# Expert stage: first slots turned where they were gathered, the first two by halves into banks of their own, and two output buffers

## The chip, the cores and the metric

The kernel runs on one core of one Trainium2 chip. The metric is device time in microseconds of one execution. Before the change the median of three runs is 669.02 us (668.96 to 669.10).

The engines in this text: TensorE (PE; its weight loads are listed apart as PEld), VectorE (DVE), ScalarE (ACT), GpSimd (POOL) and SyncE (SP). PEq, SPq and so on are the sequencers that issue for them.

## The reference, cut to what matters

Three layers follow one another in fp32: windowed attention, a mixture of four attention experts, and a layer of eight feed-forward experts. The change lies in the third. For each of 2304 tokens one expert is chosen; a gate can keep the expert of the token before. The token's row goes through that expert's two matrices and is scaled by its probability:

```python
B, S, D, E, F = (4, 576, 512, 8, 1024)
for b in range(B):
    prev_e = -1
    for s in range(S):
        fresh_e = int(np.argmax(logits[b, s]))
        if s == 0 or local_gate[b, s] < 0.5:
            e = fresh_e
        else:
            e = prev_e if prev_e >= 0 else fresh_e
        prev_e = e
        ...
        h = np.maximum(x[b, s] @ w1[e], 0.0)
        out[b, s] = p[e] * (h @ w2[e])
```

## The kernel before, in words

All engines run programs written out by hand in one block and meet by semaphores. The first two layers take the time up to about 345 us. Then tokens are sorted by expert (`dve_route` and its products on PE), and the expert stage begins near 364 us.

**Slots.** Each expert's tokens are cut into slots of 64 tokens; a slot has one expert. With these inputs 41 slots are used of 43 possible. Three experts' weights stand in buffers from the start (`NBUF = 3`); SP loads the weights of a later expert into a buffer that came free (`load_next`, L462 to L474), two loads of 2 MB each, once the output of the last slot that used it is done. For slots that free nothing SP issues the same two instructions, which then move nothing. The first expert has three slots, so the first load that moves data follows output(2).

**One slot, step by step.** The names below are used from here on.

- gather(s), POOL, L635: two indirect DMAs bring the slot's rows from DRAM into `x_all` (a buffer of four slots inside `qT`), 128 columns each, called the two halves. Semaphore `x_gathered`.
- copy_x(s), ACT, L1810: copies the slot's 256 columns into `x_slot`. Slot 0 is not copied.
- turn_x(s), DVE, L2445 (slot 0: L2456): transposes `x_slot` in blocks of 32 into `xT`. Semaphore `xT_moved`.
- fix_w1, ACT and DVE, half each, L1514 and L1870: copy the slot's first weights from their buffer into a fixed place (`w1_fix`, in `raw_all`). fix_w2 does it for the second weights (`w2_fix`, in `stage_b`). Slot 0 reads its buffers directly.
- hidden(s), PE, L1342: 64 matmuls into banks `ps[0]` and `ps[1]`. It announces its halves in `h_done`.
- relu(s), ACT, L1816: empties both banks into `hid`. Semaphore `h_moved`.
- turn_hid(s), DVE, L2449: transposes `hid` into `hidT`.
- output(s), PE, L1360: 64 matmuls into `ps[5]`; `ff_half` and `ff_done` tell of its middle and end.
- move_out(s), DVE, L2453: scales the result into the output buffer `y_slot` (in `sm`).
- store(s), POOL, L648: an indirect DMA writes the buffer to `out`. Semaphore `out_stored`.

**Order.** PE runs hidden(0), hidden(1), output(0), hidden(2), output(1), and then in a loop hidden(s), output(s - 1). hidden(s) waits for xT, for both halves of fix_w1 and, from slot 1 on, for relu of the slot before, since all slots use the same two banks. output(s) waits for turn_hid(s), for fix_w2 and for move_out(s - 1).

DVE's order at the start: turn slot 0, fix_w1 of slot 1, a few small tables (`dve_route_late`, L2356 to L2362), turn_x(1), turn_hid(0), fix_w1 of slot 2, turn_x(2), fix_w2 of slot 1, the counts (`dve_route_counts`, L2386 to L2395, which tell SP, ACT and PE how many slots and loads there are: `table_ready`), `p_slot`, move_out(0), turn_hid(1), the row indices of the stores (`dve_route_rows`, L2418 to L2429: `index_ready`), fix_w1 and turn_x of slot 3. Then the loop over s: fix_w2, wait for store(s - 1), move_out(s), turn_hid(s + 1), fix_w1 and turn_x of slot s + 2.

ACT's order at the start: copy_x(1), fix_w1 of slot 1, copy_x(2), relu(0), fix_w1 of slot 2, relu(1), fix_w2 of slot 1. Then per slot copy_x, relu, fix_w1, fix_w2. ACT's copy_x(3) also waits for SP's first two issues, whether they move data or not.

POOL gathers the first four slots, and then goes on with gather(s + 4) and store(s) by turns. Each gather waits until the one before it has landed, and until the slot of `x_all` is free. store(0) waits for the row indices.

## Time and profile before

| | before |
|---|---|
| median of 3 runs | 669.02 us |
| profiled execution, its own time | 669.38 us |
| span of the profiled execution | 667.5 us |
| around the span (669.38 - 667.5) | 1.88 us |
| mean granted TensorE clock | 0.997 |
| busy share of the span: PE, DVE, ACT, POOL | 97%, 60%, 59%, 33% |
| hidden passes from slot 1 on (L1342), output passes from slot 1 on (L1360) | 18%, 17% of the chain of waits |
| weights loaded in the expert stage | 2 MB per matrix, 4 MB per expert |

The time of a run is measured outside the profile; the span runs from the first to the last recorded instruction of one profiled execution. The chain of waits follows the work back from the last instruction; its shares say on which engine the end depended. In a timeline a row gives the start and the length in us, the engine, the line, the operation and its tiles, how many instructions are merged in it, and in square brackets how long the engine was idle before it and what released it. A pass of PE is shown as 3.66 us long, up to the end of its last matmul, but the next pass begins 3.45 us after it began: that is the pace of the passes. Tile names are those of the memory that is reused: `qT` holds gathered and turned rows, `kT` holds `hid` and `hidT`, `raw_all` and `stage_b` hold the weights in use, `sm` the output buffer.

### The profile page before, as it was taken

How to read it: one execution, taken by the hardware profiler on the slowest of the kernel's cores; microseconds unless marked ns; L12 is line 12 of the kernel's file. 1: busy time of each engine (PE TensorE's matmuls, PEld its weight loads, DVE VectorE, ACT ScalarE, POOL GpSimd, SP SyncE). 2: the span in 40 equal slices, each digit the busy share in tenths (PEclk: the TensorE clock that was granted, in tenths of full speed). 3: DMA queues.
4: the chain of work that ended last, by engine and by line, in shares of the span. 5: the costliest groups of instructions: out<-in, count | busy, mean ns of one | idle time of the engine just before them, and what ended most of it. 6: DMA issues, size and time to landing. Idle time of an engine off the chain costs nothing.

```text
span 667.5 us, 23282 instructions
## 1 busy us (share of the span) xinstructions
PE 648.3 (97%) x8569; PEld 480.8 (72%) x8569; DVE 403.7 (60%) x1049; ACT 396.7 (59%) x940; POOL 222.2 (33%) x225
## 2 busy tenths in 40 slices
PE   8999999999999999999998799999999999999997
PEld 7988777787777876776575467777777766777774
DVE  5844897259971698615658475555555546555552
ACT  4854687247872488623540256666667656667663
POOL 4410001000000000100004545766656556666573
PEclk9999999999999999999999899999999999999999
DMA  8794127421282311500017108351441771110110
GB/s 183 168 228 108 42 53 203 116 64 38 48 234 75 72 28 43 164 1 17 24 40 274 32 30 281 112 211 43 142 176 41 278 287 39 39 39 29 35 42 24
DMA packets 87527, 68.46 MB, mean 103 GB/s; under 512 B 70184, under 2 KB 70716, under 8 KB 87472
## 3 DMA queue, kind: packets, MB, share of 16 engines
q1 hardware_dynamic: 79136, 44.73, 24.0%
q0 software_dynamic: 8336, 23.01, 10.3%
q8 instruction: 32, 0.52, 0.3%
q14 instruction: 23, 0.19, 0.1%
HBM read 196.63 MB, written 10.35 MB: 310 GB/s over the span
## 4 chain that ended last, share of the span: by engine, by line
PE 87%; DMA 6%; DVE 3%; issue 2%; POOL 1%; ACT 0%; DVEq 0%; SPq 0%; POOLq 0%; ACTq 0%
PE bank L1360 18%; PE bank L1342 17%; PE bank L834 10%; PE bank L830 5%; PE bank L755 5%; PE bank L929 5%; PE bank L913 4%; PE bank L795 4%; PE bank L884 4%; PE bank L855 3%; DMA out_dram<-sm,idx_out 3%; PE bank L768 3%; PE bank L726 2%; DMA w_all<-in_moe_w_dram 2%; PE bank L733 2%
## 5 line engine op out<-in xcount | busy, mean ns | idle before, releaser
L1342 PE MATMUL bank<-raw_all,qT 128*32 128x256 f32 x2560 | 148.2, 382 | 3.5 <-ACT kT L1816 3.4
L1360 PE MATMUL bank<-stage_b,kT 128*32 128x256 f32 x2496 | 142.9, 379 | 3.3 <-DVE sm L2453 3.3
L635 POOL DMA_INDIRECT qT<-mixture_rows,idx x86 | 130.6, 1518 | 45.6 <-issue 21.6
L1342 PEld LDWEIGHTS bank<-raw_all,qT 128*32 128x32 f32 x2560 | 101.2, 111 | 42.5 <-issue 4.9
L1360 PEld LDWEIGHTS bank<-stage_b,kT 128*32 128x32 f32 x2496 | 97.9, 110 | 40.9 <-DVE sm L2453 4.6
L1514 ACT COPY stage_b<-w_all 128x2048 f32 x39 | 74.2, 1902 | 33.5 <-PE bank L1360 33.5
L1514 ACT COPY raw_all<-w_sb 128x2048 f32 x40 | 76.2, 1904 | 11.4 <-PE bank L1342 5.8
L648 POOL DMA_INDIRECT out_dram<-sm,idx_out x43 | 56.9, 1323 | 75.8 <-DVE sm L2453 41.6
L1870 DVE COPY stage_b<-w_all 128x2048 f32 x39 | 47.9, 1228 | 44.1 <-PE bank L1360 44.1
L1870 DVE COPY raw_all<-w_sb 128x2048 f32 x40 | 49.1, 1227 | 35.5 <-ACT qT L1810 31.1
L834 PE MATMUL bank<-stage_b,w_all 128*128 128x288 f32 x256 | 68.5, 413 | 0.1
L612 POOL COPY stage_b<-w_sb 128x576 f32<-128x576 f32 x8 | 5.5, 694 | 179.2 <-PE bank L834 132.5
L1525 ACT ACTIVATE pr<-sm,negmax_a 96x80 f32<-96x80 f32 (+1 forms) x168 | 59.7, 359 | 0.7 <-DVE negmax_a L1897 0.6
L834 PEld LDWEIGHTS bank<-stage_b,w_all 128*128 128x128 f32 x256 | 46.5, 190 | 12.3 <-issue 1.0
L1816 ACT ACTIVATE kT<-bank 128x512 f32<-128x512 f32 x41 | 24.5, 597 | 49.3 <-PE bank L1342 43.0
L1514 ACT COPY w_sb<-bank 128x256 f32<-128x256 f32 (+5 forms) x93 | 37.9, 422 | 26.0 <-PE bank L884 24.5
L2453 DVE TENSOR_SCALAR sm<-bank,p_slot 128x256 f32<-128x256 f32 x41 | 19.8, 484 | 43.8 <-DMA out_dram<-sm,idx_out 23.8
L755 PE MATMUL bank<-kT,qT 128*96 128x80 f32 (+1 forms) x336 | 41.6, 260 | 0.0
L755 PEld LDWEIGHTS bank<-kT,qT 128*96 128x96 f32 (+1 forms) x336 | 38.1, 177 | 3.8 <-issue 2.3
L589 POOL DMA_DIRECT2D w_sb<-in_moe_w_dram x12 | 6.5, 541 | 102.6 <-PE bank L929 74.1
L830 PE MATMUL bank<-w_all,stage_b 128*128 128x260 f32 (+1 forms) x192 | 38.9, 388 | 0.0
L929 PE MATMUL bank<-w_all,OT 128*128 128x512 f32 (+1 forms) x96 | 34.8, 530 | 0.2
(239 smaller groups left out, 988.4 us busy)
## 6 DMA issues: line engine op xcount, KB each, us to landing
w_sb<-in_moe_w_dram SPq DMA_DIRECT2D x38, 2048.0 KB
w_all<-in_moe_w_dram SPq DMA_DIRECT2D x38, 2048.0 KB
w_sb<-in_moe_w_dram POOLq DMA_DIRECT2D x12, 512.0 KB, 4.8
w_all<-in_moe_w_dram POOLq DMA_DIRECT2D x12, 512.0 KB, 4.9
mixture_rows<-y_sb SPq DMA_DIRECT2D x16, 256.0 KB, 2.2
raw_all<-in_q_dram SPq DMA_DIRECT2D x28, 144.0 KB
raw_all<-in_k_dram SPq DMA_DIRECT2D x28, 144.0 KB
v_dil<-in_v_dram SPq DMA_DIRECT2D x42, 80.0 KB, 3.7
```

Of the source, the lines that this page charges most:

```text
L635: pool.indirect_dma_start(out=x_all[:, s % XBUF, u * P:(u + 1) * P], out_offset=None, in_=pieces_of_rows, in_offset=bass.IndirectOffsetOnA ...
L648: pool.indirect_dma_start(out=halves, out_offset=bass.IndirectOffsetOnAxis(ap=idx_out[:, s:s + 1], axis=0), in_=y_slot if s + 1 < SLOTS el ...
L755: last = pe.matmul(scores_bank(b, G)[0:M, m * nk:(m + 1) * nk], qT[s][:, blk * M:(blk + 1) * M], kT[s][:, k0:k0 + nk], start=True, stop=True)
L795: last = pe.matmul(OA[h * DH:(h + 1) * DH, m * nq:(m + 1) * nq], vt[:, h, :], pt[G % 2][0:nk, m * M + h * nq:m * M + (h + 1) * nq], start= ...
L830: last = pe.matmul(to[r:r + TILE[x], 0:VW], XT[:, c, T0[x]:T0[x] + TILE[x]], wv_sb[:, c, :], start=(c == 0), stop=(c == NC - 1))
L834: last = pe.matmul(to[:, 0:PCOLS], w[:, c, x * P:(x + 1) * P], XT[:, c, half * PCOLS:(half + 1) * PCOLS], start=(c == 0), stop=(c == NC - 1))
L929: last = pe.matmul(X[r:r + nq, 0:k * P].rearrange("x (c b l) -> x c b l", c=k, b=NC), OT[:, p, T0[t]:T0[t] + nq], by_piece[:, c0:c0 + k], ...
L1342: last = pe.matmul(ps[u][j * UNIT:(j + 1) * UNIT, 0:F // PIECES_X].rearrange("x (b l) -> x b l", b=NF), x[:, (u * NC + c) * UNIT:(u * NC + ...
L1360: last = pe.matmul(y[j * UNIT:(j + 1) * UNIT, 0:DW], x[:, (u * NF + n) * UNIT:(u * NF + n + 1) * UNIT], w[:, n, h * DW:(h + 1) * DW], star ...
L1514: return nc.scalar.copy(o, i)
L1525: last = nc.scalar.activation(pr4[G % 4][0:M, m * nk:(m + 1) * nk], sm4[G % 4][0:M, m * nk:(m + 1) * nk], ACT.Exp, bias=negmax[G % 4][0:M, ...
L1870: return nc.vector.tensor_copy(o, i)
```

## The change

**Halves with banks of their own.** Slots 0 and 1 (`EARLY = 2`) have a semaphore for each of their two gathered halves (`x_early`). DVE turns each half straight from `x_all` when it lands; ACT's copies of slots 1 and 2 go, and slot 2 is turned from `x_all` as a whole. hidden(0) and hidden(1) run all matmuls of the first half and then those of the second, each behind its own wait; slot 0 uses banks `ps[6]` and `ps[7]`, so hidden(1) no longer waits for relu(0). `xT_moved` counts halves for these two slots (`turned`). The first six gather DMAs are issued without a wait.

**Two output buffers.** `y_all` has two buffers in `sm[0]`, and the last slot's `y_last` moves to `sm[1]`. Each buffer has its semaphore in `out_stored`; move_out(s) waits for store(s - 2), by counts that `y_free` works out with shifts. The loop of DVE starts one slot later for that, with slots 1 and 2 written out ahead of it.

**Order.** On DVE the counts come behind `p_slot`; the row indices come behind fix_w1 and turn_x of slot 3. On ACT relu(1) comes ahead of fix_w1 of slot 2, and fix_w2 of slot 1 no longer waits for output(0).

Three places show it as the instruction streams have it. On DVE, from the last step of the tables to the turning of hid(0), before (`tab` are tables, `qT` the gathered and turned rows, `raw_all` the fixed weights):

```order
L2337 CAST tab_i<-tab 1x44 [waits route_step]
L2456 STREAM_TRANSPOSE qT<-qT 128x256 [waits x_first,buffers_ready]
L1769 TENSOR_LOAD tab_i
L1769 ISA x2
L1870 ISA [waits ffw_first]
L1870 COPY raw_all<-w_sb 128x2048
...
L2362 CAST tab_i<-tab 1x44 [waits route_step]
L2445 STREAM_TRANSPOSE qT<-qT 128x256 [waits x_copied,route_step]
...
L2449 STREAM_TRANSPOSE kT<-kT 128x512 [waits h_moved]
```

and now:

```order
L2355 CAST tab_i<-tab 1x44 [waits route_step]
L2474 STREAM_TRANSPOSE qT<-qT 128x128 [waits x_early0,buffers_ready]
L2474 STREAM_TRANSPOSE qT<-qT 128x128 [waits x_early1]
L1792 TENSOR_LOAD tab_i
L1792 ISA x2
L1888 ISA [waits ffw_first]
L1888 COPY raw_all<-w_sb 128x2048
L2474 STREAM_TRANSPOSE qT<-qT 128x128 [waits x_early2]
L2474 STREAM_TRANSPOSE qT<-qT 128x128 [waits x_early3]
...
L2467 STREAM_TRANSPOSE kT<-kT 128x512 [waits h_moved]
```

The turning of slot 1 moved from behind the late tables and ACT's copy to right behind fix_w1, in halves that wait for the gather alone.

On PE, the first two passes with what follows them, before (`w_sb` are the weight buffers, `raw_all` the fixed weights, `w_all` and `kT` are the second weights and `hidT`):

```order
L1342 MATMUL bank<-w_sb,qT 32x256 [waits xT_moved,ffw_first]
L1342 MATMUL bank<-w_sb,qT 32x256 x31
L1342 MATMUL bank<-raw_all,qT 32x256 [waits h_moved,w1_fixed0,xT_moved,ffw_first]
L1342 MATMUL bank<-raw_all,qT 32x256 x15
L1342 MATMUL bank<-raw_all,qT 32x256 [waits w1_fixed1]
L1342 MATMUL bank<-raw_all,qT 32x256 x15
L1360 MATMUL bank<-w_all,kT 32x256 [waits hidT_moved]
```

and now:

```order
L1351 MATMUL bank<-w_sb,qT 32x256 [waits xT_moved,ffw_first]
L1351 MATMUL bank<-w_sb,qT 32x256 x15
L1351 MATMUL bank<-w_sb,qT 32x256 [waits xT_moved]
L1351 MATMUL bank<-w_sb,qT 32x256 x15
L1351 MATMUL bank<-raw_all,qT 32x256 [waits w1_fixed0,xT_moved,ffw_first]
L1351 MATMUL bank<-raw_all,qT 32x256 x7
L1351 MATMUL bank<-raw_all,qT 32x256 [waits w1_fixed1]
L1351 MATMUL bank<-raw_all,qT 32x256 x7
L1351 MATMUL bank<-raw_all,qT 32x256 [waits xT_moved]
L1351 MATMUL bank<-raw_all,qT 32x256 x15
L1383 MATMUL bank<-w_all,kT 32x256 [waits hidT_moved]
```

The second pass no longer waits for h_moved (relu), and each pass has a wait for its second half of x in the middle.

On DVE again, around the row indices (`heads_out`, `idx_out`; `sm` is the output buffer), before:

```order
L2453 TENSOR_SCALAR sm<-bank,p_slot 128x256 [waits ff_done,p_moved]
L2449 STREAM_TRANSPOSE kT<-kT 128x512 [waits h_moved]
L2412 TENSOR_SCALAR heads_out<-bank,c_half 128x43 [waits route_product]
L2412 TENSOR_SCALAR heads_out<-bank 128x43 [waits route_step]
...
L2429 CAST idx_out<-heads_out 128x43 [waits route_step]
...
L1870 ISA [waits h_done0,x_copied]
L1870 COPY raw_all<-w_sb 128x2048
L2445 STREAM_TRANSPOSE qT<-qT 128x256 [waits h_done1]
```

and now:

```order
L2471 TENSOR_SCALAR sm<-bank,p_slot 128x256 [waits ff_done,p_moved,table_ready]
L2467 STREAM_TRANSPOSE kT<-kT 128x512 [waits h_moved]
...
L1888 ISA [waits h_done0,x_copied]
L1888 COPY raw_all<-w_sb 128x2048
L2463 STREAM_TRANSPOSE qT<-qT 128x256 [waits h_done1]
L2430 TENSOR_SCALAR heads_out<-bank,c_half 128x43 [waits route_product]
L2430 TENSOR_SCALAR heads_out<-bank 128x43 [waits route_step]
...
L2447 CAST idx_out<-heads_out 128x43 [waits route_step]
```

The row indices (ten small instructions, of which the first two and the last stand here) came right behind the turning of hid(1) before; now fix_w1 and turn_x of slot 3 come ahead of them.

The diff, cut to its core:

```diff
-        y_slot, y_last = sm[0][:, 0:DW], sm[0][:, DW:2 * DW]
+        y_all, y_last = carve(sm[0], 0, 2, DW), sm[1][:, 0:DW]
...
+        x_early = [sem(f"x_early{i}") for i in range(2 * EARLY)]
...
+        out_stored = [sem(f"out_stored{i}") for i in range(2)]
...
+        def turned(s):
+
+            return 2 * min(s, EARLY - 1) + 2 if isinstance(s, int) and s < EARLY else s + EARLY + 1
...
             def gather(s):
-                if s >= 2:
-                    pool.wait_ge(x_gathered, 32 * (s - 1))
-                if s >= XBUF:
-                    pool.wait_ge(x_copied, s - XBUF + 1)
+                if s > EARLY:
+                    pool.wait_ge(x_gathered, 32 * (s - EARLY))
+                if s >= XBUF + NBUF:
+                    pool.wait_ge(x_copied, s - XBUF - NBUF + 1)
+                elif s >= XBUF:
+                    pool.wait_ge(xT_moved, turned(s - XBUF))
                 for u in range(2):
                     pool.indirect_dma_start(out=x_all[:, s % XBUF, u * P:(u + 1) * P], out_offset=None, in_=pieces_of_rows,
                                             in_offset=bass.IndirectOffsetOnAxis(ap=idx[:, s, u:u + 1], axis=0)
-                                            ).then_inc(x_first if s == 0 else x_gathered, 16)
+                                            ).then_inc(x_early[2 * s + u] if s < EARLY else x_gathered, 16)
...
+                                        in_=y_all[:, s % 2] if s + 1 < SLOTS else y_last, in_offset=None,
+                                        bounds_check=2 * B * S - 1, oob_is_err=False).then_inc(out_stored[s % 2], 16)
...
             def hidden(s, w):
+                early = isinstance(s, int) and s < EARLY
                 if isinstance(s, int):
                     pe.wait_ge(ffw_first, PIECES * 16)
-                pe.wait_ge(xT_moved, s + 1)
-                if w is w1_fix:
+                if not early:
+                    pe.wait_ge(xT_moved, turned(s))
                     pe.wait_ge(h_moved, s)
                 x = xT[0 if w is w1_fix else 1]
+                h = ps[0:2] if w is w1_fix else ps[6:8]
+
+                def unit(u, c):
+                    by_piece = w[:, c, :].rearrange("x (b j l) -> x j b l", b=NF, j=PIECES_X)
+                    for j in range(PIECES_X):
+                        last = pe.matmul(h[u][j * UNIT:(j + 1) * UNIT, 0:F // PIECES_X].rearrange("x (b l) -> x b l", b=NF),
+                                         x[:, (u * NC + c) * UNIT:(u * NC + c + 1) * UNIT], by_piece[:, j],
+                                         start=(c == 0), stop=(c == NC - 1))
+                    if u == 1 and c % 2 == 1:
+                        last.then_inc(h_done[c // 2], 1)
+
+                if early:
+                    for u in range(2):
+                        pe.wait_ge(xT_moved, turned(s) - 1 + u)
+                        for c in range(NC):
+                            if w is w1_fix and u == 0 and c % 2 == 0:
+                                pe.wait_ge(w1_fixed[c // 2], s)
+                            unit(u, c)
+                    return
                 for c in range(NC):
-                    if w is w1_fix and c % 2 == 0:
+                    if c % 2 == 0:
                         pe.wait_ge(w1_fixed[c // 2], s)
-                    by_piece = w[:, c, :].rearrange("x (b j l) -> x j b l", b=NF, j=PIECES_X)
                     for u in range(2):
-                        for j in range(PIECES_X):
-                            last = pe.matmul(ps[u][j * UNIT:(j + 1) * UNIT, 0:F // PIECES_X].rearrange("x (b l) -> x b l", b=NF),
-                                             x[:, (u * NC + c) * UNIT:(u * NC + c + 1) * UNIT], by_piece[:, j],
-                                             start=(c == 0), stop=(c == NC - 1))
-                    if c % 2 == 1:
-                        last.then_inc(h_done[c // 2], 1)
+                        unit(u, c)
...
-                act.wait_ge(x_gathered, 32 * s)
-                act.wait_ge(xT_moved, s)
+                act.wait_ge(x_gathered, 32 * (s - EARLY + 1))
+                if not (isinstance(s, int) and s == NBUF):
+                    act.wait_ge(xT_moved, turned(s - 1))
...
-            act.wait_ge(xT_moved, 1)
-            act.sem_inc(x_copied, 1)
-            copy_x(1)
             act.wait_ge(buffers_ready, 1)
             buf = buffer_of(act, 1)
             act.wait_ge(ffw_first, PIECES * 16 * 2)
             fix_w1(act_copy, buf, 1)
-            copy_x(2)
-            relu(0)
+            relu(0, bank[3])
             buf = buffer_of(act, 2)
             act.wait_ge(ffw_first, PIECES * 16 * 3)
-            act.wait_ge(h_done[1], 2)
+            relu(1)
             fix_w1(act_copy, buf, 1)
             buf = buffer_of(act, 1)
-            relu(1)
-            act.wait_ge(ff_done, 1)
             fix_w2(act_copy, buf, 1)
...
+            def turn_piece(x, s, u):
+                nc.vector.transpose(x[:, u * P:(u + 1) * P], x_all[:, s, u * P:(u + 1) * P]).then_inc(xT_moved, 1)
+
+            for u in range(2):
+                dve.wait_ge(x_early[u], 16)
+                turn_piece(xT[1], 0, u)
             buf = buffer_of(dve, 1)
             dve.wait_ge(ffw_first, PIECES * 16 * 2)
             fix_w1(dve_copy, buf, 0)
+            for u in range(2):
+                dve.wait_ge(x_early[2 + u], 16)
+                turn_piece(xT[0], 1, u)
             dve_route_late(dve)
-            dve.wait_ge(x_copied, 2)
-            turn_x(1)
             buf = buffer_of(dve, 2)
             turn_hid(0)
             dve.wait_ge(ffw_first, PIECES * 16 * 3)
             dve.wait_ge(h_done[0], 2)
             fix_w1(dve_copy, buf, 0)
             buf = buffer_of(dve, 1)
-            dve.wait_ge(x_copied, 3)
+            dve.wait_ge(x_gathered, 32)
             dve.wait_ge(h_done[1], 2)
-            turn_x(2)
+            nc.vector.transpose(xT[0], x_all[:, 2]).then_inc(xT_moved, 1)
             fix_w2(dve_copy, buf, 0)
-            dve_route_counts(dve)
             dve.wait_ge(route_product, 9)
             nc.vector.tensor_copy(p_slot[:, :], ps[3][:, 0:SLOTS]).then_inc(p_moved, 1)
+            dve_route_counts(dve)
...
                 buf = buffer_of(dve, s + 1)
-                dve.wait_ge(x_copied, s + 2)
+                dve.wait_ge(x_copied, s - NBUF + 2)
                 dve.wait_ge(h_done[0], s + 1)
...
-            move_out(0, y_slot, ff_moved)
+            move_out(0, y_all[:, 0], ff_moved)
             turn_hid(1)
+            next_slot(2)
             dve_route_rows(dve)
-            next_slot(NBUF - 1)
-            end2 = last_slot(dve, 2)
-            with dve.Fori(NBUF - 2, end2) as s:
+            for s in range(1, 3):
                 buf = buffer_of(dve, s + 1)
                 dve.wait_ge(ff_half, s + 1)
                 fix_w2(dve_copy, buf, 0)
-                dve.wait_ge(out_stored, 16 * s)
+                if s == 2:
+                    dve.wait_ge(out_stored[0], 16)
                 dve.wait_ge(ff_done, s + 1)
-                move_out(s, y_slot, ff_moved)
+                move_out(s, y_all[:, s % 2], ff_moved)
                 turn_hid(s + 1)
                 next_slot(s + 2)
-            end1 = last_slot(dve, 1)
+
+            def y_free(s, before):
+
+                dve.wait_ge(out_stored[0], 16 * (s >> 1))
+                dve.wait_ge(out_stored[1], 16 * (before >> 1))
+                return y_all[:, bass.ds(s % 2, 1)].rearrange("x o d -> x (o d)")
+
+            end3 = last_slot(dve, 3)
...
+            with dve.Fori(2, end3) as before:
+                s = before + 1
+                buf = buffer_of(dve, s + 1)
+                dve.wait_ge(ff_half, s + 1)
+                fix_w2(dve_copy, buf, 0)
+                y = y_free(s, before)
+                dve.wait_ge(ff_done, s + 1)
+                move_out(s, y, ff_moved)
+                turn_hid(s + 1)
+                next_slot(s + 2)
```

## Rows read from the trace of the kernel before

**Rows 1.** The page, part 1: busy us, share of the span, instructions.

```profile
PE 648.3 (97%) x8569; PEld 480.8 (72%) x8569; DVE 403.7 (60%) x1049; ACT 396.7 (59%) x940; POOL 222.2 (33%) x225
```

**Rows 2.** Windows: stretch, length, busy us per engine, PE clock, DMA share, GB/s.

```profile
396.85:400.30 3.45, 3.45 (x64) 2.52 (x68) 2.74 (x3) 2.44 (x2) 3.02 (x2) 1.00 0.17 57
376.60:381.70 5.10, 5.10 (x64) 3.42 (x68) 1.71 (x2) 0.00 (x0) 2.75 (x3) 0.67 0.10 29
```

**Rows 3.** Timeline, 364 to 382: start, us, engine, line, operation, tiles, [idle, releaser].

```profile
364.37 1.61 POOL L635 DMA_INDIRECT qT<-mixture_rows,idx  x1 [7.44 <-DVE idx L2323]
366.28 0.97 POOL L635 DMA_INDIRECT qT<-mixture_rows,idx  x1 [0.30 <-issue]
...
367.03 1.10 PE L1269 MATMUL bank<-causal,ident 128*128 128x512 f32 x2
...
368.94 0.45 DVE L2456 STREAM_TRANSPOSE qT<-qT 128x256 f32<-128x256 f32 x1 [1.37 <-DMA qT<-mixture_rows,idx]
...
369.53 3.66 PE L1342 MATMUL bank<-w_sb,qT 128*32 128x256 f32 x64 [1.40 <-DVE qT L2456]
370.02 1.23 DVE L1870 COPY raw_all<-w_sb 128x2048 f32 x1 [0.63 <-issue]
...
371.31 0.41 ACT L1810 COPY qT<-qT 128x256 f32<-128x256 f32 x1 [4.59 <-DMA qT<-mixture_rows,idx]
...
372.61 0.45 DVE L2445 STREAM_TRANSPOSE qT<-qT 128x256 f32<-128x256 f32 x1
...
376.59 5.35 PE L1342 MATMUL bank<-raw_all,qT 128*32 128x256 f32 x64 [3.40 <-ACT kT L1816]
```

**Rows 4.** Timeline, 383 to 397, the same columns.

```profile
383.54 0.18 DVE L2378 TENSOR_SCALAR tab<-tab 1x44 f32<-1x44 f32 x1
...
385.55 1.90 ACT L1514 COPY stage_b<-w_all 128x2048 f32 x1 [0.99 <-PE bank L1360]
...
386.24 0.16 DVE L2395 CAST tab_i<-tab 1x5 int32<-1x5 f32 x1
...
387.70 0.28 DVE L2412 TENSOR_SCALAR heads_out<-bank,c_half 128x43 f32<-128x43 f32 x1
...
389.75 0.14 SPq L469 DMA_DIRECT2D w_sb<-in_moe_w_dram  x1
389.86 0.18 DVE L2429 CAST idx_out<-heads_out 128x43 int32<-128x43 f32 x1
...
390.17 0.40 ACT L1810 COPY qT<-qT 128x256 f32<-128x256 f32 x1 [2.72 <-DMA w_all<-in_moe_w_dram]
...
390.91 2.79 POOL L648 DMA_INDIRECT out_dram<-sm,idx_out  x1 [7.17 <-ACT qT L1810]
...
395.65 0.48 DVE L2453 TENSOR_SCALAR sm<-bank,p_slot 128x256 f32<-128x256 f32 x1 [2.07 <-DMA out_dram<-sm,idx_out]
...
396.85 3.66 PE L1360 MATMUL bank<-stage_b,kT 128*32 128x256 f32 x64 [0.84 <-DVE sm L2453]
```

**Rows 5.** Timeline, 534 to 552, the same columns.

```profile
534.54 2.04 POOL L648 DMA_INDIRECT out_dram<-sm,idx_out  x1 [0.82 <-ACT qT L1810]
...
542.13 0.48 DVE L2453 TENSOR_SCALAR sm<-bank,p_slot 128x256 f32<-128x256 f32 x1 [3.60 <-DMA out_dram<-sm,idx_out]
...
543.34 3.66 PE L1360 MATMUL bank<-stage_b,kT 128*32 128x256 f32 x64 [1.02 <-DVE sm L2453]
...
551.85 3.66 PE L1360 MATMUL bank<-stage_b,kT 128*32 128x256 f32 x64 [1.40 <-DVE sm L2453]
```

**Rows 6.** Weight loads and gathers: timeline of SP and POOL; 519.13 from the chain.

```profile
400.94 0.41 SPq L469 DMA_DIRECT2D w_sb<-in_moe_w_dram  x1
...
519.13 13.65 DMA w_all<-in_moe_w_dram
...
523.02 1.82 POOL L635 DMA_INDIRECT qT<-mixture_rows,idx  x1 [0.30 <-issue]
...
530.53 1.94 POOL L635 DMA_INDIRECT qT<-mixture_rows,idx  x1 [0.85 <-DMA qT<-mixture_rows,idx]
```

More of the change, by code:

```diff
@@ L60 @@
 XBUF = 4
+EARLY = 2
 TPW = (B * S) // SLOT
@@ L1807, in copy_x, with relu @@
                     x = x_all[:, bass.ds(s % XBUF, 1)].rearrange("x o d -> x (o d)")
[L1808 to L1809 removed]
+                act.wait_ge(x_gathered, 32 * (s - EARLY + 1))
+                if not (isinstance(s, int) and s == NBUF):
+                    act.wait_ge(xT_moved, turned(s - 1))
                 nc.scalar.copy(x_slot, x).then_inc(x_copied, 1)
[L1812 removed]
+            def relu(s, h=bank[0]):
                 act.wait_ge(h_done[1], s + 1)
@@ L1863, in _ @@
             used = slots_used(act)
-            act.wait_ge(x_copied, used)
+            act.wait_ge(xT_moved, turned(used) - 1)
             with act.Fori(used, SLOTS):
@@ L2504, in _ @@
             fix_w2(dve_copy, buf, 0)
-            dve.wait_ge(out_stored, 16 * end2)
+            y = y_free(end2, end3)
             dve.wait_ge(ff_done, end1)
-            move_out(end2, y_slot, ff_moved)
+            move_out(end2, y, ff_moved)
             turn_hid(end1)
@@ L2513, in _ @@
             turn_hid(end, hidT_last)
-            dve.wait_ge(out_stored, 16 * end1)
+            y = y_free(end1, end2)
             dve.wait_ge(ff_done, end)
-            move_out(end1, y_slot, voids_free)
+            move_out(end1, y, voids_free)
             used = slots_used(dve)
```

26 lines of the change are left out of this document (11 added, 15 removed).

## The prediction

> **What bounds the kernel now.** I read the page's busy line first, then the chain of waits and the timelines of the places where the chain leaves TensorE. TensorE (PE) is busy 97% of the span [rows 1], so time can only come out of its gaps or out of passes at a low clock. In the expert stage a pass (64 matmuls, one `hidden` or one `output`) takes 3.45 us at granted clock 1.00 [rows 2], and from 400 us on the chain is almost nothing but such passes. It leaves PE at two places.
>
> The first is the start, from 368 to 397 us. PE ends its filler matmuls at 367.03 + 1.10 = 368.13, waits 1.40 for slot 0's turned rows, runs hidden(0), then waits 3.40, to 376.59, until ScalarE's (ACT's) relu(0) has emptied the one pair of banks [rows 3]. After that gap the clock is 0.67 and hidden(1) takes 5.10 instead of 3.45 [rows 2]. Later it waits 0.84 before output(2) at 396.85, because VectorE (DVE) stood 2.07 for the first store out of the one output buffer [rows 4]. From 368.13 to 396.85 are 28.7 us for six passes (hidden 0 to 3, output 0 and 1), which at 3.45 need 20.7: 8.0 us are lost.
>
> The second is at 542 to 552 us, under weight loads: DVE waits 3.60 for a store, and PE idles 1.02 and 1.40 [rows 5].
>
> **The start, step by step.** One gather lands 368.94 - 366.28 = 2.66 after its issue begins; the first one's issue is 1.61 - 0.97 = 0.64 longer, so its half is there at 364.37 + 0.64 + 2.66 = 367.7 [rows 3]. Turning 256 columns takes 0.45; for 128 the bounds are 0.22 and 0.45, I take 0.3: 368.0, so PE starts when its filler ends, at 368.15 instead of 369.53. The second half is turned at 369.25, wanted at 368.15 + 1.73 = 369.9. The extra instruction of each pair costs DVE 0.15 and hides there. hidden(0) ends at 371.6.
>
> hidden(1) wants DVE's half of its weights (370.02 + 1.23 = 371.25, nothing before it moves), ACT's half (1.90, as its copy at 385.55 [rows 4]; it no longer stands behind the copy at 371.31, and can begin when the tables are there, before 369) and slot 1's two halves, in the buffer by 371.31 [rows 3]: turned at 371.55 and 371.85. It needs no emptied banks. So it follows at about 371.65, without the 3.40 gap and without the low clock.
>
> From there PE runs if DVE keeps up: output(0) from 375.1, hidden(2) from 378.55, output(1) from 382.0 to 385.45. DVE by the durations of [rows 3, 4]: the late tables end at 371.85 + 1.4 = 373.25 (before from 371.25 to 372.61), a register load of 0.6 and the turn of hid(0) at 0.7 make it 374.6, the weights of slot 2 375.9, its turn 376.35, the second weights 377.6, p_slot 0.2, the counts 386.24 + 0.16 - 383.54 = 2.86, hence 380.65; then move_out(0) and the turn of hid(1), 396.85 - 395.65 = 1.20: 381.9 against 382.0. This fits by 0.1 only; each 0.1 late is 0.1 lost.
>
> hidden(3) hangs on the counts: from their end at 386.40 to SyncE's (SP's) first issue at 389.75 are 3.35, to ACT's copy at 390.17 another 0.42 [rows 4]. So the copy starts at 380.65 + 3.77 = 384.4, and copy, hand-over, DVE's weights and turn (0.40 + 0.15 + 1.23 + 0.45) give 386.6: PE waits 1.1. Then the row indices, now behind this turn, 389.86 + 0.18 - 387.70 = 2.34: 388.85; a register load (0.63 before 370.02 [rows 3]), weights 1.23, and 1.20 again: output(2) starts at 391.9, after a second wait of about 1.6. Before it started at 396.85: **5.0 us gained**, and of the 8.0 lost 3.0 remain. move_out(1) waits for no store now, so the 2.07 is gone, and what is late instead is the row indices.
>
> **The middle.** With two buffers move_out waits for the store two slots back. The store issued at 534.54 let DVE go at 542.13, 7.6 later [rows 5]; two slots are 13.8. Both gaps close: **2.42 gained**. The other stores never held PE.
>
> **What becomes late: the gathers under the first weight load.** PE moves by 5.0, but GpSimd (POOL) only by about 1.2, since its first store waits for the row indices (end 388.85 against 390.04) and gather(5) is queued behind that store, store(1) behind gather(5), gather(6) behind store(1). The first real load follows output(2): SP issues it at 391.9 + 3.45 + 0.64 = 396.0. The 0.64 is 400.94 against the pass end at 400.30 [rows 2, 6]. gather(6)'s second half issues near 400.2. That is some 3.6 behind the issue of the load's second half, 0.6 after the first. A gather begun at 523.02, 3.9 behind such an issue at 519.13, let its successor go only at 530.53, 7.5 later [rows 6]: gather(6) lands at 407.7. ACT's copy must start 2.3 (0.40 + 0.15 + 1.23 + 0.45 + 0.05) ahead of the pass; hidden(6) is due at 391.9 + 5 x 3.45 = 409.15, so the copy at 406.85: **0.8 lost**. Bounds: 0 if the gather lands as in a quiet stretch (2.66), 3.4 if gather(5) is caught as well (below). In later loads gathers are a slot further ahead, and nothing waits.
>
> In the rows an issue by POOL takes 0.97 with DVE at small work, 1.82 beside a DVE copy (523.02) and 2.79 across two (390.91) [rows 3, 4, 6]. The Trainium skill, SBUF — State Buffer, section "SBUF: two separate sides", says that while VectorE copies fp32 within SBUF, GpSimd cannot write the descriptors of its DMAs; by that rule the denser DVE of the new start holds POOL up, which speaks against the change. The rows agree in size.
>
> The register work for the alternating buffer lies before the wait for the pass in every slot and costs nothing. Its cover: DVE's move_out and turn (1.20) have 3.45 to be done in. The last slots move nothing.
>
> **Sum.** -5.0 - 2.4 + 0.8 = -6.6 on the profiled execution: span 667.5 to 660.9, with its 1.88 around it 662.8. The profiled execution, 669.38, stands 0.36 above the median of 669.02, so **662.4 us**.
>
> **Rivals.**
> - *gather(5) is caught by the load too.* Behind store(0) (issue at 389.7, 1.0 to 2.8 long) its two halves issue from about 391.5, each 0.97 to 1.82: the second between 392.8 and 396. If it falls past the load's start at 396.0, it lands 7.5 later, at 403.5 at worst; hidden(5), due at 402.25, comes 2.4 to 3.5 late and gather(6) adds up to 1.4. For it speak the 2.79, against it that most combinations end by 395. Time: 662.4 + 2 to 3.5, some 665.
> - *The clock falls at the two waits left (1.1 and 1.6 within 7 us).* One pass at 0.67 costs 5.10 - 3.45 = 1.65: 664.1. It fell after 3.40 idle, not after 1.40 [rows 2, 3, 5].
> - *The start gains little*, as DVE, now with the turning of whole slots, sets the pace: the middle's 2.4 and at most 2 more, 665 to 666.6. For it: the margin of 0.1 before output(1). Against: the removed waits (1.40, 3.40, 2.07) are not DVE's work.
> - *Slower than before: gather(5) lands only when the whole load has.* The load's second half alone takes 13.65 [rows 6]; landing at 410 puts hidden(5) at 412.3, 10 late: 662.4 - 0.8 + 10 = 671.6. It decides from a landing past 407.4. Against: no gather row shows more than about 7.5. By the Trainium skill, DMA: Bandwidth & Descriptors, section "Queues, rings and completion order", the DMA engines take turns between queues packet by packet, so a small gather would not wait out a large load; the 7.5 agrees with that.
>
> **How the numbers follow.** Forecast 0.62 (its own range 660.7 to 663.4: no late gather and shorter waits, or 1 us more), gather(5) caught 0.15, clock 0.08, little gain at the start 0.08, slower 0.03; the rest, 0.04, is a loss somewhere that cancels the gain to within 0.2%. A difference under 0.2% (1.3 us) cannot be told from none here. Faster 0.93, same 0.04, slower 0.03. The range 660.7 to 665.6 takes in the forecast, the clock and most of the two cases near 665.
>
> **What would show it.** In the changed profile: hidden(0) at 368.2 with no idle before it; no idle of PE up to the end of output(1) near 385.5 and clock 1.00 throughout; then about 1.1 ahead of hidden(3), released by DVE's turn, and 1.6 ahead of output(2) at 391.9; no wait of DVE for out_dram that PE feels, none near 530 to 550; under the first load (396 to 410) a wait of ACT's copy for a gather, and one gap of PE below 1.5. Wrong would be: a clock under 1.00 after 370, PE waiting for the turn of hid(1) by more than 0.5, or a gap over 2 us under the first load.

## The result, and the profile after

The changed kernel takes 663.06 us (median of four runs; three lie between 661.34 and 663.13, a fourth, disturbed, took 971.77 and is left out of the ratio) against 668.99 us for the kernel before: ratio 0.9882, 95% interval 0.9857 to 0.9907. The two medians divide to 0.9911, a little outside that interval; the repeat below, six runs against 23, gives a ratio of 0.9889. Forecast were 662.4 us and 660.7 to 665.6. The profiled execution took 663.13 us, its span is 661.3.

Part 1 of the page of the changed kernel, in answer to [rows 1]:

```profile
PE 648.2 (98%) x8569; PEld 479.1 (72%) x8569; DVE 403.5 (61%) x1051; ACT 395.9 (60%) x938; POOL 217.4 (33%) x225
```

The work of each engine is the same within 5 us; PE's gaps became shorter. In the chain of waits the hidden passes and the output passes now have 20% each; before, the hidden passes (L1342) had 17% and the output passes (L1360) 18%, so the table on the kernel before has these two the wrong way round. PE's timeline at the start of the expert stage (start, us, engine, line, operation, tiles, idle time before and its releaser), in answer to [rows 3, 4]:

```profile
369.31 1.10 PE L1278 MATMUL bank<-causal,ident 128*128 128x512 f32 x2
370.35 3.66 PE L1351 MATMUL bank<-w_sb,qT 128*32 128x256 f32 x64
373.82 3.64 PE L1351 MATMUL bank<-raw_all,qT 128*32 128x256 f32 x64
377.28 3.64 PE L1383 MATMUL bank<-w_all,kT 128*32 128x256 f32 x64
380.73 3.64 PE L1351 MATMUL bank<-raw_all,qT 128*32 128x256 f32 x64
384.18 3.64 PE L1383 MATMUL bank<-stage_b,kT 128*32 128x256 f32 x64
388.36 3.66 PE L1351 MATMUL bank<-raw_all,qT 128*32 128x256 f32 x64 [0.54 <-DVE qT L2463]
393.48 3.66 PE L1383 MATMUL bank<-stage_b,kT 128*32 128x256 f32 x64 [1.46 <-DVE kT L2467]
```

Hidden(0) follows the filler without idle time, hidden(1) follows hidden(0); the 1.40 and the 3.40 of [rows 3] are gone. Two waits are left, ahead of hidden(3) and of output(2), at the places that the prediction named; it gave 1.1 and 1.6 for what became 0.54 and 1.46. The windows (length, busy us of PE, PEld, DVE, ACT, POOL, then the granted clock) show that neither lowers the clock, where [rows 2] had 0.67:

```profile
373.82:388.36 14.54, 14.00 (x260) 8.20 (x255) 10.14 (x27) 6.96 (x7) 6.65 (x6) 1.00 0.11 30
388.36:393.48 5.12, 3.66 (x64) 2.00 (x65) 4.24 (x14) 2.61 (x3) 1.84 (x1) 1.00 0.01 3
393.48:400.39 6.91, 6.91 (x129) 5.04 (x133) 4.06 (x6) 4.80 (x4) 5.66 (x4) 1.00 0.37 82
```

What sets the two waits stands in the timeline of DVE, SP and ACT:

```profile
382.25 0.16 DVE L2413 CAST tab_i<-tab 1x6 int32<-1x6 f32 x1
...
385.77 0.14 SPq L474 DMA_DIRECT2D w_sb<-in_moe_w_dram  x1
...
386.18 0.41 ACT L1834 COPY qT<-qT 128x256 f32<-128x256 f32 x1 [4.42 <-DMA w_all<-in_moe_w_dram]
386.73 1.23 DVE L1888 COPY raw_all<-w_sb 128x2048 f32 x1 [3.18 <-ACT qT L1834]
387.87 0.44 DVE L2463 STREAM_TRANSPOSE qT<-qT 128x256 f32<-128x256 f32 x1
388.23 0.28 DVE L2430 TENSOR_SCALAR heads_out<-bank,c_half 128x43 f32<-128x43 f32 x1
...
390.39 0.18 DVE L2447 CAST idx_out<-heads_out 128x43 int32<-128x43 f32 x1
391.14 1.23 DVE L1888 COPY stage_b<-w_all 128x2048 f32 x1 [0.57 <-issue]
```

The counts end at 382.41. SP's first issue comes 3.36 later and copy_x(3) 0.41 after that, and DVE stands idle for 3.18 us in front of fix_w1(3), with the row indices queued behind it.

In the middle, where PE idled 1.02 and 1.40 [rows 5], all passes follow at their pace:

```profile
541.97 3.66 PE L1351 MATMUL bank<-raw_all,qT 128*32 128x256 f32 x64
545.43 3.66 PE L1383 MATMUL bank<-stage_b,kT 128*32 128x256 f32 x64
548.88 3.66 PE L1351 MATMUL bank<-raw_all,qT 128*32 128x256 f32 x64
```

### The profile page after: what moved, and what is told of

The parts are those of the page before. It is cut to its first block, busy times and chain, and to the rows that moved or that the text cites. A ratio compares the mean times of both kernels' runs of the same rounds, so it can differ in the third digit from the quotient of the medians.

```text
span 661.3 us, 23265 instructions
## 1 busy us (share of the span) xinstructions
PE 648.2 (98%) x8569; PEld 479.1 (72%) x8569; DVE 403.5 (61%) x1051; ACT 395.9 (60%) x938; POOL 217.4 (33%) x225
## 4 chain that ended last, share of the span: by engine, by line
PE 94%; DVE 3%; issue 1%; POOL 0%; SPq 0%; DVEq 0%; ACT 0%; POOLq 0%; DMA 0%
PE bank L1351 20%; PE bank L1383 20%; PE bank L843 10%; PE bank L839 6%; PE bank L764 5%; PE bank L938 5%; PE bank L922 4%; PE bank L804 4%; PE bank L893 4%; PE bank L864 3%; PE bank L777 3%; PE bank L735 2%; PE bank L742 2%; PE bank L731 2%; PE bank L869 1%; PE bank L957 1%
## 5 line engine op out<-in xcount | busy, mean ns | idle before, releaser
L642 POOL DMA_INDIRECT qT<-mixture_rows,idx x86 | 132.8, 1544 | 54.3 <-issue 22.4
L1351 PE MATMUL bank<-raw_all,qT 128*32 128x256 f32 x2560 | 146.5, 379 | 0.5 <-DVE qT L2463 0.5
L1351 PEld LDWEIGHTS bank<-raw_all,qT 128*32 128x32 f32 x2560 | 99.4, 110 | 39.5 <-DVE qT L2463 1.0
L655 POOL DMA_INDIRECT out_dram<-sm,idx_out x43 | 49.7, 1156 | 63.5 <-DVE sm L2471 45.2
L2471 DVE TENSOR_SCALAR sm<-bank,p_slot 128x256 f32 (+1 forms) x41 | 19.8, 484 | 27.9 <-PE bank L1383 24.1
```

What stands on the lines that cost most here:

```text
L642: pool.indirect_dma_start(out=x_all[:, s % XBUF, u * P:(u + 1) * P], out_offset=None, in_=pieces_of_rows, in_offset=bass.IndirectOffsetOnA ...
L655: pool.indirect_dma_start(out=halves, out_offset=bass.IndirectOffsetOnAxis(ap=idx_out[:, s:s + 1], axis=0), in_=y_all[:, s % 2] if s + 1 < ...
L1351: last = pe.matmul(h[u][j * UNIT:(j + 1) * UNIT, 0:F // PIECES_X].rearrange("x (b l) -> x b l", b=NF), x[:, (u * NC + c) * UNIT:(u * NC + ...
```

## The experiments

Every run is measured the same way. The filler's end is where the expert stage could begin on PE. From there to the start of output(2) are six passes (the *start*), from output(2) to the last pass 75 more (the *rest*). At 3.453 us a pass the least possible is 20.7 and 259.0. A ratio is against the kernel before, timed beside the kernel on the same chip; the two kernels before with one run have none.

| kernel | filler's end | start | rest | sum | median us | ratio, 95% interval |
|---|---|---|---|---|---|---|
| before | 368.13 | 28.72 | 262.05 | 290.77 | 669.02 | |
| before, again | 370.53 | 28.66 | 261.43 | 290.09 | 671.10 (one run) | |
| before, third | 369.64 | 30.17 | 259.72 | 289.89 | 670.01 (one run) | |
| changed | 370.41 | 23.07 | 259.00 | 282.07 | 663.06 | 0.9882 [0.9857, 0.9907] |
| changed, again | 368.91 | 23.11 | 259.00 | 282.11 | 662.21 | 0.9889 [0.9861, 0.9918] |
| buffers alone | 370.41 | 27.66 | 259.00 | 286.66 | 667.31 | 0.9949 [0.9924, 0.9974] |
| early slots alone | 370.38 | 25.51 | 263.53 | 289.04 | 669.96 | 0.9997 [0.9975, 1.0018] |
| slots 0, 1 whole | 369.37 | 24.51 | 258.99 | 283.50 | 663.64 | 0.9904 [0.9871, 0.9937] |
| one bank pair | 370.89 | 24.04 | 258.99 | 283.03 | 664.05 | 0.9910 [0.9879, 0.9941] |
| both of these | 369.20 | 25.77 | 259.00 | 284.77 | 664.56 | 0.9918 [0.9885, 0.9950] |
| rows first | 369.60 | 21.42 | 259.00 | 280.42 | 660.24 | 0.9858 [0.9829, 0.9887] |
| rows first, again | 370.33 | 21.46 | 259.00 | 280.46 | 661.46 | 0.9868 [0.9842, 0.9894] |
| slot 3 direct | 370.38 | 20.68 | 259.00 | 279.68 | 660.57 | 0.9852 [0.9825, 0.9879] |
| slot 3 direct, again | 370.25 | 20.68 | 259.00 | 279.68 | 659.48 | 0.9849 [0.9822, 0.9876] |

**The changed kernel again**, unchanged.

> The changed kernel once more, beside the kernel before. Theory (the expert stage gained 8.7 us in the first profile: 5.65 from the end of the filler to output(2), 3.04 from there to the last passes; 2.28 were lost ahead of it, where nothing was changed, 1.5 of them at a granted clock of 0.56 to 0.58 between 348 and 352 us): the loss ahead of the stage belongs to the execution, so the profile may show the stage's 8.7 again with or without the low clock at 348 to 352; the time is 661 to 663.5. Rival (the loss ahead of the stage is the price of the change): the same 2.3 us in every profile of the changed kernel, and none in any kernel with the old expert stage.

The sum is the same within 0.04; the filler's end lies 1.5 earlier. The stage repeats, what comes ahead of it varies.

**The two buffers alone**, in the kernel before.

```diff
-        y_slot, y_last = sm[0][:, 0:DW], sm[0][:, DW:2 * DW]
+        y_all, y_last = carve(sm[0], 0, 2, DW), sm[1][:, 0:DW]
...
+        out_stored = [sem(f"out_stored{i}") for i in range(2)]
...
```

> The kernel before with two output buffers and nothing else of the change. Theory (the buffers close both gaps under the weight loads, 3.0 us from pass to pass, and at the start free move_out(1) from its 2.07 behind store(0), worth 1.0 at PE, where hidden(3) ends): 4.0 us faster than before, some 665. Rival (the middle's gaps were a matter of the loads' timing, which the start moves): at most 1 us faster.

PE of this kernel in the start:

```profile
371.66 3.66 PE L1343 MATMUL bank<-w_sb,qT 128*32 128x256 f32 x64 [1.25 <-DVE qT L2457]
378.88 5.29 PE L1343 MATMUL bank<-raw_all,qT 128*32 128x256 f32 x64 [3.56 <-ACT kT L1817]
383.99 3.64 PE L1361 MATMUL bank<-w_all,kT 128*32 128x256 f32 x64
```

The waits for slot 0 and for relu(0) and the pass at low clock (383.99 - 378.88 = 5.11) are there as before; the wait ahead of output(2) and the whole loss of the rest are gone. 4.11 gained against the first profile of before, 4.0 were expected; against the other two profiles of before it is 3.43 and 3.23.

**The early slots alone**: the changed kernel, but move_out(s) waits for store(s - 1), as with one buffer.

```diff
                 fix_w2(dve_copy, buf, 0)
+                dve.wait_ge(out_stored[0], 16)
                 if s == 2:
-                    dve.wait_ge(out_stored[0], 16)
+                    dve.wait_ge(out_stored[1], 16)
...
-                dve.wait_ge(out_stored[0], 16 * (s >> 1))
-                dve.wait_ge(out_stored[1], 16 * (before >> 1))
+                dve.wait_ge(out_stored[0], 16 * (after >> 1))
+                dve.wait_ge(out_stored[1], 16 * (s >> 1))
```

> The changed kernel with move_out(s) waiting for store(s - 1), as with one output buffer; all else as changed. Theory (move_out(1) must then wait for store(0), which begins near 391.4 behind the row indices and lands 4.3 later, so output(2) starts 3.4 later than now, and the middle's 3.0 come back): 6.4 us slower than the changed kernel, about as fast as the kernel before (669), some 2 us below it at best. Rival (the start's gain is the halves' and the banks'): 3.0 slower than the changed kernel, 666.

PE and DVE of this kernel at output(2), and PE in the middle:

```profile
394.69 0.48 DVE L2471 TENSOR_SCALAR sm<-bank,p_slot 128x256 f32<-128x256 f32 x1 [2.36 <-DMA out_dram<-sm,idx_out]
395.89 5.07 PE L1383 MATMUL bank<-stage_b,kT 128*32 128x256 f32 x64 [3.91 <-DVE kT L2467]
...
544.20 3.66 PE L1383 MATMUL bank<-stage_b,kT 128*32 128x256 f32 x64 [1.65 <-DVE sm L2471]
...
552.37 3.66 PE L1383 MATMUL bank<-stage_b,kT 128*32 128x256 f32 x64 [1.06 <-DVE sm L2471]
```

6.97 of the 8.70 are lost, though the whole early part is in. For the passes, which come earlier, the row indices are late in the changed order; store(0) stands behind them, and with one buffer's wait output(2) waits for that store: 3.91 idle, and its own pass at a low clock (0.70 in that window). Each part alone gains 4.11 and 1.73, together 8.70; by the ratios the buffers alone gain 0.5%, the early slots alone nothing, both together 1.1 to 1.2%. So the second buffer takes away a wait that the earlier passes would run into. How much of that wait is the order of the row indices was not tried with one buffer's wait.

**Slots 0 and 1 turned whole.**

```diff
-                turn_piece(xT[1], 0, u)
+            nc.vector.transpose(xT[1], x_all[:, 0]).then_inc(xT_moved, 2)
...
```

Slot 1 is changed in the same way.

> The changed kernel with one thing undone: the rows of slots 0 and 1 are turned whole, after both halves of their gather, not by halves. Theory: TensorE has only two idle times left in the start (0.53 and 1.46 us), both set by VectorE's chain to the counts and the row indices; turning by halves only lets the first pass begin earlier, and what it gains there is given back at these two waits. Expected: filler's end to the last pass 282.1 us as in the changed kernel, within 0.3. Rival: the halves carry what they save at the first pass, about 1.2 us; then 283.3.

My theory fell. The two waits are the same to 0.01, and all is 1.43 later. DVE's timeline shows why:

```profile
370.15 0.45 DVE L2478 STREAM_TRANSPOSE qT<-qT 128x256 f32<-128x256 f32 x1 [1.35 <-DMA qT<-mixture_rows,idx]
...
377.24 1.23 DVE L1888 COPY raw_all<-w_sb 128x2048 f32 x1 [1.33 <-PE bank L1351]
...
387.12 1.23 DVE L1888 COPY raw_all<-w_sb 128x2048 f32 x1 [3.18 <-ACT qT L1834]
```

DVE's chain to the counts is no clock of its own: fix_w1(2) waits for hidden(1) to release the fixed weights, so a later first pass shifts the counts, the waits behind them and the end by the same amount. Here it begins 3.04 after hidden(1) did (374.20). In the changed kernel it is 3.03 (376.85 and 373.82): there DVE comes to the copy just as the weights are released, so no idle time shows the tie.

**Hidden(0) and hidden(1) in one pair of banks.**

```diff
-                h = ps[0:2] if w is w1_fix else ps[6:8]
+                h = ps[0:2]
+                if early and s == 1:
+                    pe.wait_ge(h_moved, 1)
...
-            relu(0, bank[3])
+            relu(0)
```

> The changed kernel with one thing undone: hidden(0) and hidden(1) share one pair of PSUM banks again, so hidden(1) waits for relu(0). Theory: the old wait of 3.40 was long because ACT copied rows ahead of relu(0); these copies are gone, so hidden(1) waits only some 0.9 us, the granted clock stays at 1.00, VectorE's chain shifts by some 0.7, and the two later waits take up the rest: filler's end to the last pass 282.8, 0.7 above the changed kernel. Rival: the banks are what the start's gain rests on: the 3.4 us wait and the pass at low clock (1.65) come back, 287.

PE of this kernel:

```profile
370.84 3.66 PE L1353 MATMUL bank<-w_sb,qT 128*32 128x256 f32 x64
375.25 3.66 PE L1353 MATMUL bank<-raw_all,qT 128*32 128x256 f32 x64 [0.75 <-ACT kT L1842]
378.70 3.66 PE L1385 MATMUL bank<-w_all,kT 128*32 128x256 f32 x64
```

The theory holds on what matters: 0.75 instead of 3.40, and the clock stays up. The cost is 0.96, not 0.7, since the later waits take up nothing here either. Banks of their own are worth 1.0, halves 1.4. The 3.40 went for another reason, which ACT's timeline of the kernel before shows:

```profile
375.44 0.40 ACT L1810 COPY qT<-qT 128x256 f32<-128x256 f32 x1 [1.34 <-DMA qT<-mixture_rows,idx]
375.75 0.59 ACT L1816 ACTIVATE kT<-bank 128x512 f32<-128x512 f32 x1
```

Hidden(0) had ended at 373.19, but relu(0), at 375.75, stood in ACT's order behind copy_x(2), and that waited until 375.44 for its gather. Without the copies relu(0) begins at 374.56 here, 0.06 after hidden(0)'s end. The copies were not tried by themselves.

**Both undone.**

> The changed kernel with both undone: slots 0 and 1 turned whole, hidden(0) and hidden(1) in one pair of PSUM banks; two output buffers and the counts from shifts stay. Theory: VectorE's chain now shifts by more than the two waits can take up: hidden(1) some 2.2 us later, the counts 1.9 later: filler's end to the last pass 284.0, 1.9 above the changed kernel, more than the two alone together (0 and 0.7). Rival: the two costs add, 282.8.

2.70 above the changed kernel; the two alone make 1.43 + 0.96 = 2.39. They add, with 0.3 more in the wait ahead of hidden(3) (0.84 instead of 0.54). Neither number expected was right, as both rested on the waits taking something up. The starts now part the gain of 5.65: from before to the buffers alone 28.72 - 27.66 = 1.06, from there to this kernel (copies gone, new orders, not parted from each other) 1.89, from this to the changed kernel (halves and banks) 2.70.

**The row indices ahead of slot 3**, into DVE's idle 3.18.

```diff
-            next_slot(2)
             dve_route_rows(dve)
+            next_slot(2)
```

> The changed kernel with one part of the change undone: on VectorE the row indices come ahead of the weights and the turn of slot 3 again. Theory (what is left at the start is VectorE's order: it idles 3.18 us for ScalarE's copy of slot 3 and only then works out the row indices, 2.3 us, ahead of move_out(1)): the indices fall into the 3.18, hidden(3) starts as before, output(2) follows it without its wait of 1.46, the first store comes 4.4 us earlier: 1.5 us faster than the changed kernel. Rival (the order does not matter, output(2) waits for ScalarE or the weights): no difference within 0.3 us.

PE and DVE of this kernel:

```profile
384.81 0.19 DVE L2447 CAST idx_out<-heads_out 128x43 int32<-128x43 f32 x1
385.90 1.23 DVE L1888 COPY raw_all<-w_sb 128x2048 f32 x1 [0.91 <-ACT qT L1834]
387.54 3.66 PE L1351 MATMUL bank<-raw_all,qT 128*32 128x256 f32 x64 [0.54 <-DVE qT L2463]
391.02 3.64 PE L1383 MATMUL bank<-stage_b,kT 128*32 128x256 f32 x64
```

The wait ahead of output(2) is gone: 1.65 gained over the changed kernel, and the repeat gives the same within 0.05. The wait ahead of hidden(3) stays, as it is ACT's copy behind SP's issue that sets it.

**Slot 3 turned straight from the gathered rows.**

```diff
...
-                dve.wait_ge(x_copied, s - NBUF + 2)
+                if isinstance(s, int) and s == 2:
+                    dve.wait_ge(x_gathered, 64)
+                else:
+                    dve.wait_ge(x_copied, s - NBUF + 2)
...
+                    nc.vector.transpose(xT[0], x_all[:, 3]).then_inc(xT_moved, 1)
...
```

ACT's copy_x(3) goes, and with it the wait for SP's first two issues that DVE's fix_w1(3) stood behind. That wait guards slot 3's weights where an expert has no tokens, so this kernel serves to measure and does not replace the other.

> The changed kernel with VectorE turning slot 3 straight from the gathered rows as it does for slots 0 and 1, so that its chain does not stand behind ACT's copy of slot 3's rows, and the guard for an expert without tokens left out. Theory: VectorE's 3.18 us idle ahead of the weights' sums of slot 3 is what makes the row indices late, and its place in the order is all that TensorE's two waits (0.53 and 1.46) hang on: both go, filler's end to the last pass 282.1 - 2.0 = 280.1, some 0.4 us faster than the kernel in which the row indices are made ahead of slot 3. Rival: the order of the row indices is all there is, the wait of 0.53 ahead of hidden(3) is set by the weights' landing or another engine: 280.4 to 280.6, no faster than that kernel.

Windows of the start in this kernel:

```profile
370.31:396.00 25.69, 25.69 (x477) 15.54 (x480) 20.28 (x47) 14.94 (x12) 16.86 (x13) 1.00 0.13 36
```

PE is busy in all of it. Both waits are gone, start and rest are at their least, and nothing is left to gain in this stage without fewer or faster passes. Run again beside the kernel with the rows first, to tell the two apart:

> The changed kernel with the row indices made ahead of slot 3, again, on one chip with the kernel whose slot 3 is turned straight from the gathered rows. Theory: it has the one wait of 0.54 and 280.4 us from the filler's end to the last pass, 0.7 more than the other; its median is 0.7 above the other's. Rival: the 0.7 is within what the stretch ahead of the stage varies by, and the medians differ by less than 0.3 or the other way.

> The kernel whose slot 3 is turned straight from the gathered rows (it leaves out the guard for an expert without tokens), again, beside the one with the row indices ahead of slot 3. Theory: no idle TensorE in the start, 279.7 us from the filler's end to the last pass, median 0.7 below the other's. Rival: no difference beyond 0.3 in the medians.

The sums differ by 0.74 and 0.78, as expected. The medians of these two differ by 1.98, but ranges of 659.56 to 662.68 and 659.12 to 662.06 do not separate kernels 0.8 apart. Both beat the changed kernel: by the sums 1.65 and 2.4 us.

**The kernel before, two more profiles.** The changed kernel's profile had its filler's end 2.28 later than the first profile of before, in code that the change leaves alone.

> The kernel before, profiled a second time. Theory: what the changed kernel lost ahead of the expert stage (2.28 us in its profile) is a matter of the run: the program's first us and the granted clock near 350 us differ between runs of one kernel. Expected: filler's end to the last pass 290.8 us again, within 0.3, and a filler's end anywhere from 368 to 371. Rival: the kernel before always reaches the filler's end at about 368.1 and the changed code (its longer program) costs the 1 to 2 us: then 368.1 again, within 0.3.

> The kernel before, profiled a third time, for the same question. Theory: filler's end to the last pass 290.8 within 0.3, the filler's end 0.3 or more away from 368.13 in this profile or in the second. Rival: 368.1 within 0.3 in both.

The filler's end moved by up to 2.40 in the kernel before itself: the rival falls. The larger part of it is the clock near 350 us. This window in the first profile of before, in its second, in the changed kernel's first and in its second (from four traces):

```profile
348.00:352.00 4.00, 3.48 (x24) 1.66 (x22) 3.23 (x11) 1.70 (x4) 0.03 (x1) 1.00 0.17 66
```

```profile
348.00:352.00 4.00, 4.00 (x12) 1.55 (x10) 2.44 (x11) 0.98 (x3) 0.00 (x0) 0.60 0.00 0
```

```profile
348.00:352.00 4.00, 4.00 (x13) 1.59 (x12) 2.43 (x11) 1.24 (x3) 0.00 (x0) 0.57 0.03 8
```

```profile
348.00:352.00 4.00, 4.00 (x24) 1.92 (x22) 3.19 (x12) 1.33 (x3) 0.00 (x0) 1.00 0.18 70
```

Either kernel has it at either clock. From the start of the four matmuls near 347 to the filler's end it is 21.39 or 21.40 us in all four profiles with 1.00 there, of before and of other kernels, and 22.76 to 23.03 in the ten others. The rest of the difference lies in the program's first 8 us: the first product with `band_p` begins at 6.87 to 7.73 in the three profiles of before and at 7.03 to 8.15 in the ten with the early slots. The theory's other half was too narrow: the sum of before is 290.09 and 289.89, not 290.8 within 0.3. Its rest varies (262.05, 261.43, 259.72): PE's gaps under the loads near 545 and 552 were 1.02 and 1.40 in the first profile, 0.25 and 1.46 in the second, and one of 0.50 in the third. And hidden(1) after the same wait of 3.4 to 3.5 took 5.14, 4.94 and 6.34 to the next pass.

## Why the prediction was right

**The start: 5.0 forecast, 5.6 to 7.1 found** (28.72, 28.66 and 30.17 of before against 23.07). Each named step is there: no idle before hidden(0) and hidden(1), clock 1.00, DVE in time for output(1), one wait behind SP's issue and one behind the row indices. The term was 0.65 short against the profile it was worked out from, as the counts ended 12.0 after the filler and not 12.5. I had added up recorded lengths, but instructions of DVE that stand next to each other follow sooner: above, the copy of 1.23 begins at 386.73 and the turning behind it at 387.87, 1.14 later. The steps behind the counts were right to 0.1: 3.36 to SP's issue, 0.41 to ACT's copy. The prediction has this chain as DVE's own work; that it also hangs on hidden(1) at fix_w1(2), with no margin, it did not see.

**The middle: 2.42 forecast, 3.05 found** against the first profile. The bracketed idle begins at a pass's recorded end, 0.2 behind its pace, so two gaps of 1.02 and 1.40 cost 1.23 and 1.61 by the starts of the passes. The other 0.2 is one more store: the prediction says that the others never held PE, but the pass after 407.21 began 3.68 later, behind a move_out that had waited 2.59 for a store. Against the other two profiles of before the term is 2.43 and 0.72, so its size is in part luck. That the wait two slots back closes every such gap is shown: the rest is 258.99 to 259.00 in all ten profiles that have it, and 263.53 in the early slots alone, which wait as with one buffer.

**The gathers under the first load: 0.8 forecast, nothing found.** This is the term that was wrong in kind, by its margin. The lateness itself came as forecast, in the timelines of POOL and ACT:

```profile
395.65 1.99 POOL L642 DMA_INDIRECT qT<-mixture_rows,idx  x1 [0.30 <-issue]
...
399.49 1.88 POOL L642 DMA_INDIRECT qT<-mixture_rows,idx  x1 [0.53 <-DMA qT<-mixture_rows,idx]
401.68 0.94 POOL L642 DMA_INDIRECT qT<-mixture_rows,idx  x1 [0.30 <-issue]
...
408.07 0.40 ACT L1834 COPY qT<-qT 128x256 f32 x1 [1.97 <-DMA qT<-mixture_rows,idx]
...
410.75 1.50 PE L1351 MATMUL bank<-raw_all,qT 128*32 128x256 f32 x24
```

gather(6)'s second half was issued 8.2 after output(2) began (8.3 forecast), and ACT did wait 1.97 for it; but it landed 6.4 after its issue, not 7.5, and hidden(6) at 410.75 has no idle before it: its rows were turned about 0.5 earlier. One landing time from another load was taken for a constant, though the trace of before has a second one, of the same gather beside the same load:

```profile
401.33 0.94 POOL L635 DMA_INDIRECT qT<-mixture_rows,idx  x1 [0.30 <-DVE sm L2453]
...
407.62 0.97 POOL L635 DMA_INDIRECT qT<-mixture_rows,idx  x1 [3.26 <-DMA qT<-mixture_rows,idx]
```

Issued 0.39 after the load's first issue at 400.94 [rows 6], it had landed by 407.62, after 6.3. The two rows together give 6.3 to 7.5 and put the term between nothing and 0.8.

**The register work at the end: nothing forecast, 0.13 found.** The last pass, the move_out and the store that follow its start, before:

```profile
658.90 3.66 PE L1360 MATMUL bank<-raw_all,pr 128*32 128x256 f32 x64
...
659.33 0.48 DVE L2453 TENSOR_SCALAR sm<-bank,p_slot 128x256 f32<-128x256 f32 x1 [1.66 <-PE bank L1360]
...
660.92 1.00 POOL L648 DMA_INDIRECT out_dram<-sm,idx_out  x1 [6.15 <-DVEq L2519]
```

and in the changed kernel:

```profile
652.48 3.66 PE L1383 MATMUL bank<-raw_all,pr 128*32 128x256 f32 x64
...
653.05 0.48 DVE L2471 TENSOR_SCALAR sm<-bank,p_slot 128x256 f32 x1 [1.79 <-PE bank L1383]
...
654.63 1.00 POOL L655 DMA_INDIRECT out_dram<-sm,idx_out  x1 [6.14 <-DVEq L2560]
```

The store begins 2.15 after the last pass began instead of 2.02. It is 2.02 in all three profiles of before and 2.13 to 2.15 in those with two buffers, the buffers alone among them. The 0.13 lies ahead of move_out, which begins 0.57 after the last pass began instead of 0.43: part of the work for the alternating buffer stands behind the wait for the pass, and not ahead of it as the prediction has it. In the loop it is behind the wait too (move_out at 425.09, 0.53 after the pass that began at 424.56), but there it has cover; at the end it has none.

**The whole.** The stage gained 8.70 in the two profiles compared, 6.6 were forecast (the misses of 0.65, 0.63 and 0.8 make the difference), and the profiled execution became 6.25 faster, since its filler's end was 2.28 later. The mechanism was right, but that the total came so close is luck in part, two misses of opposite sign: a stage gain undersized by 1.2 to 2.1, by the profile of before that one takes, and a stretch ahead of it that varies by 2.4 from run to run. The filler's end lies at 369.4 on average in three profiles of before and at 370.0 in ten of kernels with the early slots. Nearly all of the 0.5 between them is in the program's first 8 us (7.22 against 7.73 on average), in code that the change leaves alone and with ranges that overlap; whether the change has a part in it is open.

**The rivals.** gather(5)'s second half was issued across the load's first issue (395.65 to 397.64 against 397.56) and landed within 3.84, by 399.49: not caught. POOL's issues did become longer beside the denser DVE (1.76 and 1.99 for gather(5), 0.98 and 0.95 before), but no pass waited for them. The clock did not fall at the two waits. The start did not gain little, though the margin was right to be doubted: with either half of the early part undone the loss comes through in full. Nothing came near the slower case. By the Trainium skill, DMA: Bandwidth & Descriptors, section "Queues, rings and completion order", the DMA engines take turns between the queues that have work for them. The trace agrees: the gather had landed 6.4 after its issue, by 408.07, while the two 2 MB loads were still moving (406 GB/s from 408 to 410).

## What to carry to other kernels

Before counting a shorter first step as hidden by a later wait, ask whether the chain that ends that wait starts from the same step; here it did, and 1.4 us came through whole. What one part of a change makes late (the first store, behind the row indices) may be cheap only beside another part: ahead of output(2) PE waited 1.46 with the second buffer and 3.91 without its use. So cost the parts alone and together. Where an engine idles with ready work queued behind the waiting instruction, move that work ahead: 1.65 us for one line.

## What the runs showed of the hardware

A granted clock of 1.00 is the level of 2.4 GHz, 0.50 that of 1.2 GHz, and a value between them is a window with both. Over 348 to 352 us it was between 0.57 and 0.78 in 10 of 14 profiles, with PE busy 4.00 of 4.00 us there, and 1.00 in the other four. In the changed kernel's first profile it was 1.00 up to 348, 0.63 in the next us, 0.50 in the two after that, 0.67 in the fourth, and 1.00 again from 352; PE had been busy throughout from 339 on, last with twelve matmuls of 128x9, as in its second profile, where the clock stayed. The four matmuls at 347.5 took 3.02 us in the changed kernel's first profile and 1.96 in its second. After the wait of 3.4 to 3.5 ahead of hidden(1) the clock over the pass was 0.67, 0.69 and 0.54 in three profiles of one kernel; after waits of 1.45 and 1.46 it was 1.00 in all five profiles that have one. Of the twelve issues of gathers by POOL in the changed kernel's start (366 to 396) six took 0.94 to 0.97 and four 1.76 to 2.26, these four where DVE copied weights (377.39 with 2.26, DVE's copy from 376.85 on); two lay between, 1.14 and 1.61.
